# ScalarE's copy of attention's output moved to the front of its step, and one second-layer matrix of the soft mixture loaded during the experts

## The edit

Three things change. In attention, ScalarE's copy of the group's output (`out_t`) is the first thing in its step, ahead of the copy of the turned probabilities and of the exponential. The soft mixture gets a place for its first second-layer matrix that is held from the experts' stage on: SyncE issues that load when expert 2's turn in its loop begins, ahead of the waits and loads of that expert, and `EXTRA`, the number of second-layer matrices with a place of their own, goes from 2 to 3, so that matrix e waits for `h_step` of e - 3 in place of e - 2. The program is built with 2 KB of scratch for dynamic DMAs in each partition, in place of the default, and `proj` shares the room behind the token sums.

```diff
--- before.py
+++ after.py
             for step in range(STEPS + LAG + GS):
                 unit, n = step // UT, step % UT
+                if step % GS == 0 and step >= 2 * GS:
+                    act.wait_ge(pv_done, step // GS - 1)
+                    if step > 2 * GS:
+                        act.wait_ge(back_done, step // GS - 2)
+                    nc.scalar.activation(out_t[:, :], pv_of(step // GS - 2), ACT.Copy).then_inc(out_copied, 1)
                 if LAG <= step < STEPS + LAG:
...
                     nc.scalar.activation(probs[step % RING][:, :, :], sc[step % 2], ACT.Exp, bias=row_max[:, step % 4:step % 4 + 1],
                                          accum_out=den[:, step % (2 * UT):step % (2 * UT) + 1]).then_inc(probs_ready, 1)
-                if step % GS == 0 and step >= 2 * GS:
-                    act.wait_ge(pv_done, step // GS - 1)
-                    if step > 2 * GS:
-                        act.wait_ge(back_done, step // GS - 2)
-                    nc.scalar.activation(out_t[:, :], pv_of(step // GS - 2), ACT.Copy).then_inc(out_copied, 1)
                 if slot_at(step) == CENT:
...
         h_hi, h_lo = sb("h_hi", [P, FC, N], F32R), sb("h_lo", [P, FC, N], F32R)
         assert 2 * FC * N >= s.NT * DM
+        shared.hold_second_layer_slot(ctx)
         rows = sb("rows", [TL, TT, DM])
...
             sp.dma_start(shared.phi[:, :, :], phi.rearrange("(c p) n -> p c n", p=P)).then_inc(shared.phi_loaded, 16)
             for e in range(1, E):
+                if e == 2:
+                    shared.load_ahead(sp, v2)
                 if e >= 2:
...
         sb = lambda name, shape, dt=F32: ctx.enter_context(nc.sbuf_tensor(name, shape, dt))
         sem = lambda name: ctx.enter_context(nc.semaphore(name))
-        EXTRA = 2
+        EXTRA = 3
         assert shared.sums_at == -(-nc.sbuf_base // 32) * 32
-        sb("sums_room", [P, NT * DM])
+        sums_room = sb("sums_room", [P, 2 * s.FC * s.CHUNK])
+        assert 2 * s.FC * s.CHUNK >= NT * DM + GT * P
         x2 = shared.x2
+        assert shared.ahead_at == -(-nc.sbuf_base // 32) * 32
         extra = sb("soft_extra", [P, EXTRA * KC * F])
         out_sb = extra[:, 0:NT * DM].rearrange("p (t n) -> p t n", t=NT)
         slots = shared.soft_slots
         w1s = [y.rearrange("p (c n) -> p c n", c=KC) for y in slots]
         w2_at = [extra[:, u * KC * F:(u + 1) * KC * F] for u in range(EXTRA)]
         w2_at += [x2[:, :, :].rearrange("p t n -> p (t n)")[:, 0:KC * F]] + slots[:E - EXTRA - 1]
-        w2s = [y.rearrange("p (c n) -> p c n", c=FC) for y in w2_at]
+        w2s = [shared.ahead] + [y.rearrange("p (c n) -> p c n", c=FC) for y in w2_at[1:]]
         parts_at, ys_at = shared.slot_at[6], shared.slot_at[5]
...
         room = sb("soft_room", [P, KC * GT * P])
         xt = [room[:, c * GT * P:(c + 1) * GT * P] for c in range(KC)]
-        proj = sb("proj", [P, GT * P])
+        proj = sums_room[:, NT * DM:NT * DM + GT * P]
         disp = sb("disp", [P, NT, SL])
...
 
         phi_loaded = shared.phi_loaded
-        w2_loaded = [sem(f"w2_loaded{e}") for e in range(E)]
+        w2_loaded = [shared.ahead_loaded] + [sem(f"w2_loaded{e}") for e in range(1, E)]
         w2_rest = sem("w2_rest")
...
             for u in range(shared.EARLY, E):
                 shared.load_soft(sp, w1, u)
-            for e in range(E):
+            for e in range(1, E):
                 if e == EXTRA:
...
         self.x2 = self.nc.alloc_sbuf_tensor_at("x2", [P, s.NT, s.DM], F32, offset=self.sums_at)
 
+    def hold_second_layer_slot(self, ctx):
+
+        self.ahead_at = -(-self.nc.sbuf_base // 32) * 32
+        s = self.s
+        ahead = ctx.enter_context(self.nc.sbuf_tensor("soft_ahead", [P, s.KC * s.F], F32))
+        self.ahead = ahead[:, :].rearrange("p (c n) -> p c n", c=s.FC)
+
+    def load_ahead(self, sp, v2):
+        sp.dma_start(self.ahead, v2[0].rearrange("(c p) n -> p c n", p=P)).then_inc(self.ahead_loaded, 16)
+
     def load_sums(self, sp, y):
...
     from concourse.bass_utils import run_bass_kernel_spmd as _run
 
-    nc = _bacc.Bacc("TRN2", target_bir_lowering=False, num_devices=1)
+    nc = _bacc.Bacc("TRN2", target_bir_lowering=False, num_devices=1, dynamic_dma_scratch_size=2048)
     arrays, args = {}, []
```

More of the change, by code:

```diff
@@ L775, in _, with experts @@
             v.tensor_scalar(shared.list_rows[0:s.TILE, 0:s.COLS], lists_ps, k["dummy_f"][0:s.TILE, 0:1], None, ALU.add)
-def experts(nc, s, k, w1, w2, v1, phi, dram, shared):
+def experts(nc, s, k, w1, w2, v1, v2, phi, dram, shared):
     E, KC, FC, F, DM, NT = s.E, s.KC, s.FC, s.F, s.DM, s.NT
@@ L1447, in __init__ @@
         self.x_stored = [sem(f"x_stored{j}") for j in range(s.XRING)]
+        self.ahead_loaded = sem("ahead_loaded")
         self.piece_hi = sem("piece_hi")
@@ L1574, in build @@
         shared.hold_second(ctx)
-        experts(nc, s, k, w1, w2, v1, phi, dram, shared)
+        experts(nc, s, k, w1, w2, v1, v2, phi, dram, shared)
         soft_mixture(nc, s, k, v1, v2, dram, shared, out)
```

## The computation

```python
# attention: 2 x 8 heads, 768 tokens, head width 64
mask = q_assign[:, :, :, None] == k_assign[:, :, None, :]
scores = np.where(mask, scale * np.matmul(q, k.transpose(0, 1, 3, 2)), -1e9)
attn = np.exp(scores - scores.max(-1, keepdims=True))
attn = attn / (attn.sum(-1, keepdims=True) + 1e-09)
x = np.matmul(attn, v)                        # then 1536 x 512
# sparse mixture: 8 experts, w1[e] 512 x 1024, w2[e] 1024 x 512
out[mask] += top2_w[mask, k, None] * (np.maximum(x[mask] @ w1[e], 0.0) @ w2[e])
# soft mixture: 32 slots, 4 of each of 8 experts, matrices of the same shapes
logits = x @ phi
slot_input = softmax_over_tokens(logits).T @ x
for e in range(E):
    slot_out[e] = np.maximum(slot_input[e] @ w1[e], 0.0) @ w2[e]
return softmax_over_slots(logits) @ slot_out
```

## Where the time went without the edit

| what | before |
|---|---|
| median of 3 runs | 719.59 us (717.92 to 719.99) |
| the profiled execution: time, span of its trace | 719.64 us, 717.3 us |
| mean granted clock of TensorE over the span | 0.959 |
| busy over the span: TensorE, VectorE, ScalarE, GpSimd | 651.9, 382.7, 318.5, 237.5 us |
| TensorE busy, 20 to 270 us (attention) | 239.91 us |
| TensorE busy, granted clock, DMA rate, 340 to 630 us (experts) | 287.74 us, 1.00, 174 GB/s |
| TensorE busy, granted clock, DMA rate, 662 to 702 us (both layers of the soft mixture) | 34.36 us, 0.95, 332 GB/s |
| GpSimd's 13 stores of zeros to y_sums and one to x_rows, 16 to 24 us | 256 KB each, 0.54 us to issue one, 10.0 us from issue to landing for the 13 |

### Profiler output for the unedited kernel

One profiled execution on the slowest core, in us unless ns is written; L12 is line 12 of the kernel. 1 busy time (PEld: TensorE's weight loads), 2 busy tenths in 40 slices (PEclk: granted clock), 3 DMA queues, 4 the chain that ended last, 5 costly groups with the idle time before them and its releaser, 6 DMA issues.

```text
span 717.3 us, 10960 instructions
## 1 busy us (share of the span) xinstructions
PE 651.9 (91%) x4018; PEld 543.9 (76%) x4018; DVE 382.7 (53%) x626; ACT 318.5 (44%) x567; POOL 237.5 (33%) x312
## 2 busy tenths in 40 slices
PE   2899999999999991899999999999999999947986
PEld 1767767777776771899999999999999999734334
DVE  6767787886878766455344353534344441123222
ACT  5666665756666754024344342534243341112002
POOL 8993827456380000340413214060504123200000
PEclk9999999999999996599999999999999999978998
DMA  8902020202201000262744628090826958679994
GB/s 283 339 1 87 1 89 17 74 23 67 89 1 46 1 23 23 64 192 92 228 104 166 164 102 229 12 312 8 264 67 202 298 215 267 183 258 394 343 363 178
DMA packets 48514, 105.23 MB, mean 147 GB/s; under 512 B 6168, under 2 KB 14360, under 8 KB 48080
## 3 DMA queue, kind: packets, MB, share of 16 engines
q1 hardware_dynamic: 39712, 86.17, 33.9%
q0 software_dynamic: 8752, 18.38, 10.9%
HBM read 87.54 MB, written 16.99 MB: 146 GB/s over the span
## 4 chain that ended last, share of the span: by engine, by line
PE 52%; DMA 3%; DVE 1%; SPq 1%; issue 1%; ACT 0%; DVEq 0%; POOLq 0%; ACTq 0%
PE psum_c L911 13%; PE psum_c L913 12%; PE psum_c L912 12%; PE psum_d L1279 2%; DMA w_plain<-in_moe_w 2%; PE psum_c L933 2%; PE psum_c L906 1%; PE psum_c L945 1%; PE psum_d L1227 1%; PE psum_c L947 1%; PE psum_c L946 1%; PE psum_c L958 1%; SPq L1206 1%; PE psum_d L1260 1%; DMA x<-y_sums 1%
## 5 line engine op out<-in xcount | busy, mean ns | idle before, releaser
L889 POOL DMA_INDIRECT y_sums<-y_rows,give x32 | 52.0, 1625 | 204.8 <-ACT y_rows L1001 189.6
L462 DVE TENSOR_REDUCE row_max<-psum_a 128x1 f32<-128x768 f32 x96 | 91.5, 954 | 37.6 <-PE psum_a L553 37.1
L375 ACT ACTIVATE probs<-psum_a,row_max 128x768 f32<-128x768 f32 x96 | 86.5, 902 | 31.1 <-DVE row_max L462 30.0
L911 PE MATMUL psum_c<-x_hi,w_parts 128*128 128x416 f32 x256 | 91.2, 356 | 0.6 <-DVE h_lo L1060 0.6
L913 PE MATMUL psum_c<-x_lo,w_parts 128*128 128x416 f32 x256 | 90.3, 353 | 0.0
L912 PE MATMUL psum_c<-x_hi,w_parts 128*128 128x416 f32 x256 | 90.0, 352 | 0.0
L1060 DVE SCALAR_TENSOR_TENSOR h_lo<-psum_c,h_hi 128x416 fp32r<-128x416 f32 x64 | 37.8, 590 | 96.0 <-ACT h_hi L1011 95.9
L1537 DVE TENSOR_TENSOR w_parts<-w_plain,w_parts 128x2048 fp32r<-128x2048 f32 x30 | 68.6, 2289 | 32.6 <-ACT w_parts L1515 32.6
L563 PE MATMUL psum_a<-ident,probs 128*128 128x128 f32 x576 | 82.5, 276 | 3.3 <-DVE p_t L466 3.3
L911 PE MATMUL psum_c<-h_hi,w_parts 128*128 128x416 f32 x224 | 80.0, 357 | 0.0
L1011 ACT ACTIVATE h_hi<-psum_c 128x416 fp32r<-128x416 f32 x64 | 33.2, 518 | 104.1 <-PE psum_c L913 104.1
(11 more groups left out here) (233 smaller groups left out, 1064.1 us busy)
## 6 DMA issues: line engine op xcount, KB each, us to landing
w_plain<-in_moe_w SPq DMA_DIRECT2D x34, 1024.0 KB, 12.1
w_plain<-in_moe_w SPq DMA_DIRECT2D x12, 2048.0 KB, 13.9
soft_extra<-in_moe_w SPq DMA_DIRECT2D x2, 2048.0 KB, 24.5
y_sums<-zeros POOLq DMA_DIRECT2D x13, 256.0 KB, 10.0
early_room<-in_q SPq DMA_DIRECT2D x8, 384.0 KB, 4.2
early_room<-in_k SPq DMA_DIRECT2D x8, 384.0 KB, 4.5
early_room<-in_v SPq DMA_DIRECT2D x16, 192.0 KB, 2.5
x_rows<-x_all SPq DMA_DIRECT2D x8, 384.0 KB, 3.4
```

The source lines that it names most:

```text
L375: nc.scalar.activation(probs[step % RING][:, :, :], sc[step % 2], ACT.Exp, bias=row_max[:, step % 4:step % 4 + 1], accum_out=den[:, step % ...
L462: nc.vector.tensor_reduce(row_max[:, step % 4:step % 4 + 1], sc[step % 2], AX.XY, ALU.max, negate=True).then_inc(max_done, 1)
L889: nc.gpsimd.indirect_dma_start(out=dram["y"], out_offset=bass.IndirectOffsetOnAxis(ap=give[:, t:t + 1], axis=0), in_=y_rows[:, t, :], in_o ...
L911: nc.tensor.matmul(out, hi, a_hi, start=first, stop=False)
```

## On the chip

Faster: a run takes 1.7% less time than it did.

The changed kernel takes 706.60 us (median of 4 runs, 705.71 to 707.31), beside 718.75 us for the kernel before (4 runs, 717.25 to 719.99). The ratio is 0.9831 with a 95% interval of 0.9806 to 0.9856: 12.15 us less. The profiled execution took 706.64 us and its trace spans 704.1 us.

A forecast was written before the change was run, and what follows sets the result against it. It took TensorE to bound attention, and late second-layer matrices to hold TensorE up at the end; savings of 4.5 + 4.3 + 1.2 = 10 us gave 709.5 us, with a range of 706.0 to 713.5 us.

The forecast's parts named there:

- the two terms at the end: After attention: the second layer ending 4.3 us earlier, and perhaps 1.2 us saved on the first output products.
- TensorE's waits for ScalarE's copy in attention: Attention: 15 waits totalling 6.1 us should go; 4.5 us counted, as some comes back as waits for VectorE.
- the copy fits into ScalarE's idle time: Attention: the 0.48 us copy fits ScalarE's 1.30 us gap at the step's front and starts about 2 us earlier.
- The second layer: Soft mixture: one 2 MB matrix less lands the last 6.3 us earlier; TensorE ends the stage 4.3 us earlier.
- the early load costs nothing in the experts: Experts' stage: the extra matrix is loaded where the queues have room, at no cost.
- 1.2 us from a faster start of the output stage: Output stage: first products run slowly (0.77 us for one) after gaps; fewer gaps save perhaps 1.2 us.
- The cost of the smaller scratch: GpSimd's 14 zero stores held up 130 us, near 840 us; milder, under 10 us. Slower by over 0.3%: 0.05.

## Afterwards

### Why the prediction was right, and where its terms were off

The forecast was 709.5 us, 10 us less, and the kernel takes 706.60 us, 12.15 us less, by the two causes that were named. The sizes were off, in both directions: the copy was worth 8.5 us where 4.5 were counted, and the two terms at the end (4.3 and 1.2 us) gave 3.2 us on top of it. That the sum came this near, 0.6 us inside the low end of the range of 706.0 to 713.5 us, is in part luck, since these errors have opposite signs.

**Main cause: TensorE's waits for ScalarE's copy in attention.** The forecast took them as worth 6.1 us, the idle time in the list of waits, and counted 4.5 us, since VectorE would hold TensorE up instead. With the copy at the front of its step and nothing else changed, the kernel took 709.78 us beside 718.28: 8.5 us less. This term was sized at half of its worth, for two reasons. The list of waits shows 0.39 us for one wait, but each cost 0.62 us. From the start of the six matmuls ahead of the wait to the start of the one that waits it was 1.26 us before and is 0.69 us now, 0.57 us less; the matmuls behind the wait gave 0.05 us more. And nothing came back: TensorE's waits for VectorE's copy of the turned probabilities are 3.3 us in the trace before and 3.3 us after, and each group from the third to the fourteenth kept 0.60 to 0.62 us. Fourteen of the 15 waits went; the last one, 0.6 us, stayed. From the first turn of attention's output to the last, with 13 of the 14 waits in between, the traces show 7.9 us less in all five kernels with the copy moved; what the first wait gave can't be told from the start of that turn, which moves by 1.3 us between kernels that have this wait.

**That the copy fits into ScalarE's idle time** was true, and not needed. Placed between the copy of the turned probabilities and the exponential, where it delays the exponential, it gave attention the same end (261.82 us against 262.07 us at the front and 269.87 us before). At the front it starts 1.2 us ahead of the copy of the turned probabilities, where it started 1.6 us behind it: 2.8 us earlier against the step, not the 2 us that were forecast.

**The second layer** was forecast to end 4.3 us earlier (4.5 us by the forecast's own figures, 702.5 less 698), because TensorE and no longer the loads would set its length. It does: the second layer takes 13.95 us without a gap, in place of 17.07 to 18.20 us in the four traces with the loads of before, so 3.1 to 4.3 us less. In time it gave 3.2 us on top of the copy (709.78 to 706.60). The reason given, that one matrix of 2 MB less lets the last one land 6.3 us earlier, was half of the mechanism. With that matrix loaded early but the others released as late as before, the kernel took 709.57 us, no better than with the copy alone (709.78): the queue fell from 387 to 111 and 145 GB/s between 650 and 660 us, and so moved 2.36 MB less there, as much as the early load had taken off it. With the earlier releases but the matrix back in the full queue, it took 708.00 us, 1.8 us of the 3.2 us. Only both together give the 706.6 us. The change had both, so the size came out about right for a reason that was told incompletely. That the early load costs nothing in the experts held: the stretch from attention's end to the token sums is 369.02 us, beside 368.45 to 369.21 us in kernels without that load.

**1.2 us from a faster start of the output stage** is not settled. With the copy alone, the second layer still waits three times (0.19, 0.78 and 1.54 us), and the output stage takes 13.67 us, as in the changed kernel (13.66). The slow products at 0.77 us of the trace before ran at a granted clock of 0.50 (703.3 to 706.4 us), and the same waits do not always bring that about: of the six traces in which the second layer waits, three have an output stage of 13.7 us and three one of 14.9 to 16.2 us. Both traces without such waits have 13.7 us, which is too few to say that the change keeps the stage fast.

**The cost of the smaller scratch**, the forecast's way to a slower kernel, did not show: with the 2 KB alone the kernel took 718.64 us beside 718.28, ratio 1.0009 (0.9997 to 1.0021), and GpSimd issued its stores 0.54 us apart as before.

What stays open: the copy alone gave 8.5 us and the early load with its third place alone 5.3 us, together 13.8 us, but the change gave 12.15 us. The intervals allow for it, and the stages at the end, with their differing clocks, vary by as much from trace to trace.

### What to carry to other kernels

A short wait of TensorE, repeated, can cost more than the idle time in the list of waits (here 0.62 us for 0.39 us listed): measure it from start to start, with a group that did not wait as the yardstick. Here it went away as soon as the result was ready in time, so look which instruction of the other engine stands ahead of the one that is waited for and has slack. And when a full queue delivers late, ask what releases its next loads: here a load taken out of it gained nothing (709.57 against 709.78 us) until the next ones were released a step earlier as well (706.60 us); the earlier release by itself gained 1.8 us (708.00 us). Check the rate just ahead of the next release, not only the mean.

### What the runs showed of the hardware

The same instructions ran at differing clocks in the soft mixture. From the first turn of the token sums to the first second-layer product, kernels with the same work took 43.4 us where the granted clock of the first layer was 1.00, and 45.3 to 46.0 us where it was 0.91 to 0.93. The output stage took 13.7 us at a mean of 0.93 to 1.00, 14.88 us at 0.87 (the kernel before), 15.05 us at 0.88 (the early load with the releases of before) and 16.15 us at 0.79 (the copy in the middle). One product of 128x512 starts 0.23 us after the one before at a granted clock of 1.00, and 0.43 us after it at 0.50 (695 to 700 us with the copy in the middle), the two levels of 2.4 and 1.2 GHz. Ahead of the slow stretch at 695.11 us TensorE had waited three times, up to 1.55 us, and then 0.96 us for ScalarE; with the copy at the front it had waited nearly as long (up to 1.54 us, then 0.96 us) and the granted clock was 1.00 until 700 us.

Scratch for dynamic DMAs of 2 KB in each partition was enough for 14 stores of 256 KB issued 0.54 us apart, with a median of 10.0 us from issue to landing (4.7 to 11.4). The 14 were issued within 8 us, so by these figures most of them were under way at once.
